# Attention output kept with channels on partitions: accumulators stored unfolded with inverse sums, halves added and normalised in the mixer

## The diff under test

Attention no longer transposes its accumulators: `out_t` goes to DRAM as it is, both halves (`store_a`, `store_b`), 576 columns a head. VectorE inverts the pair's sums, and they are stored one element each (`store_inverse`). The q load takes rows tile by tile, so that sums lie in token order. The mixer loads for each tile both halves and the inverse sums broadcast over 64 partitions, into two slots used in turn; GpSimd adds the halves (VectorE in batch 0) and multiplies, and the result is split directly, with no transpose. Tiles of batch b+1 are now split during `spatial(b)`, tile by tile (`X_TILES`).

```diff
-                    src[0:2 * MAIN].rearrange("(p t r) d -> p t r d", t=SHARED, r=2),
+                    src[0:2 * MAIN].rearrange("(t p r) d -> p t r d", t=SHARED, r=2),
...
-            def store(j):
-                sp.wait_ge(s["fold_evac"], 4 * j + 4)
-                sp.wait_ge(s["sums_moved"], 2 * j + 2)
...
+            def store_a(j):
+                sp.wait_ge(s["acc_evac"], 4 * j + 3)
+                for part in range(2):
+                    sp.dma_start(x_dram[j, part, 0], out_t[part * DH:(part + 1) * DH, 0:T]
+                                 ).then_inc(s["a_stored"], 16)
+
+            def store_b(j):
+                sp.wait_ge(s["acc_evac"], 4 * j + 5)
...
+            def store_inverse(j):
+                sp.wait_ge(s["inverse_ready"], j + 1)
...
+                        sp.dma_start(inv_dram[j, par, 0:MAIN].rearrange("(t p) -> p t", p=P), inverse[:, tiles]
+                                     ).then_inc(s["inverse_stored"], 16)
...
-            def fold(g):
-
-                for i, n in enumerate(FOLDS[g]):
-                    mm = nc.tensor.transpose(misc[:, i * P:(i + 1) * P], out_t[:, n * P:(n + 1) * P], ident)
-                mm.then_inc(s["fold_done"], 1)
...
+            def invert_sums(j):
+
+                dve.wait_ge(s["sums_moved"], 2 * j + 2)
+                dve.wait_ge(s["inverse_stored"], 64 * j + 1)
+                nc.vector.reciprocal(inverse[:], sums[:]).then_inc(s["inverse_ready"], 1)
...
+    X_TILES = ((0,), (1, 2), (3,), (4,))
+
+    def x_part(t, part):
+
+        return x_slots[:, t % 2, part, :, 0:rows_of(t)]
...
+    def load_inverse(eng, b, t):
+
+        rows = rows_of(t)
+        for par in range(2):
+            eng.dma_start(x_part(t, 2)[par * DH:(par + 1) * DH],
+                          inv_d[b, par, :, t * P:t * P + rows].unsqueeze(0).to_broadcast([DH, KD, rows])
+                          ).then_inc(x_loaded[t], 16)
...
+        def load_x(b, t):
+            rows = rows_of(t)
+            if t >= 2 or not (isinstance(b, int) and b == 0):
+                sp.wait_ge(s["x_lo"], QT * b + max(t - 1, 0))
+            for part in range(2):
+                sp.dma_start(x_part(t, part), xd[b, :, part, :, t * P:t * P + rows]).then_inc(x_loaded[t], 16)
+            if not (t < 2 and isinstance(b, int) and b == 0):
+                load_inverse(sp, b, t)
...
         def normalise_x(b):
-            pool.wait_ge(s["x_inverse"], b + 1)
-            pool.sem_inc(s["scatter_go"], 1)
             for t in range(QT):
-                rows = x_in[:, t, :, 1:P + 1].rearrange("p k (h d) -> p k h d", h=2)
...
+                if not (isinstance(b, int) and b == 0):
+                    pool.wait_ge(x_loaded[t], 64 * (b + 1))
+                    pool.sem_inc(s["scatter_go"], 1)
+                    nc.gpsimd.tensor_tensor(x_part(t, 0), x_part(t, 0), x_part(t, 1), ALU.add
+                                            ).then_inc(s["x_summed"], 1)
+                pool.wait_ge(s["x_summed"], QT * b + t + 1)
+                pool.sem_inc(s["scatter_go"], 1)
+                nc.gpsimd.tensor_tensor(x_part(t, 0), x_part(t, 0), x_part(t, 2), ALU.mult
+                                        ).then_inc(s["x_normed"], 1)
...
-        def turn_x(b, t):
...
-            for k in range(KD):
-                mm = nc.tensor.transpose(x_bank(t)[:, k * P:(k + 1) * P], x_in[:, t, k, 1:P + 1], ident)
-            mm.then_inc(s["x_turned"], 1)
...
-        def spatial(b, ms=range(KD)):
+        def spatial(b, ms=range(KD), more=True):
             for m in ms:
                 act.wait_ge(s["gated_ready"], KD * b + m + 1)
                 nc.scalar.copy(gate_h[:, m, 0:T], gated[m % 2][:]).then_inc(s["gate_hi"], 1)
+                for t in X_TILES[m] if more else ():
+                    x_high(b + 1, t)
```

More of the change, by code:

```diff
@@ L52 @@
 SKIP = 1 << 20
-XW = 2 * DH + 2
+X_COLS = 2 * 3 * KD * P
 GATE_BELOW = -1.5 * 2.0 ** -23
@@ L98, in shape_constants, with attention @@
     return c
-FOLDS = ((0, 1), (2, 3), (4, 5, 6), (7, 8))
-def attention(nc, ctx, q, k, v, x_dram, shape_consts, consts, consts_loaded, w_in, stage, win_h,
+def attention(nc, ctx, q, k, v, x_dram, inv_dram, shape_consts, consts, consts_loaded, w_in, stage, win_h,
               sorted_dram, filled):
@@ L145, in attention @@
     row_sum = sb("row_sum", [P, NT])
-    x_pair = sb("x_pair", [P, QT - 1, XW])
-    x_rest = sb("x_rest", [P, DH + 2])
+    sums = sb("sums", [P, NT])
+    inverse = sb("inverse", [P, NT])
     pad_row = sb("pad_row", [P, ROW])
@@ L194, in attention @@
         0: (None, ("prep", 1, 2)),
-        1: (("fold", 2), None),
-        2: (None, ("fold", 3)),
+        1: (None, None),
+        2: (None, None),
         3: (None, ("prep", 0, 0)),
@@ L199, in attention @@
         5: (None, ("prep", 0, 2)),
-        6: (("fold", 0), None),
+        6: (None, None),
         7: (None, ("prep", 1, 0)),
-        8: (("fold", 1), ("prep", 1, 1)),
+        8: (None, ("prep", 1, 1)),
     }
@@ L214, in extra @@
             return None
[L215 to L220, removed]
-            return None
-        pair = j - 1 if n < AHEAD else j
-        return job + (None, pair, "fold_evac", 4 * pair + job[1] + 1)
+        if n >= AHEAD and not after:
+            return None
+        pair = j + 1 if n >= AHEAD else j
+        return job + (pair, "prep_evac", prep_number(pair, *job[1:]) + 1)
     def extra_before(j, n, slot, before, after):
@@ L284, in load_v @@
                 sp.dma_start(v_nat[par][:], v_d[head]).then_inc(v_loaded[par], 16)
-            def store(j):
-                sp.wait_ge(s["fold_evac"], 4 * j + 4)
-                sp.wait_ge(s["sums_moved"], 2 * j + 2)
[L289 to L294, removed]
+            def store_a(j):
[6 more added lines that the diff above has]
+                for part in range(2):
+                    rows = slice(part * DH, (part + 1) * DH)
+                    sp.dma_start(x_dram[j, part, 1, :, MAIN:T], out_t[rows, T:T + REM]
+                                 ).then_inc(s["b_stored"], 16)
+                    sp.dma_start(x_dram[j, part, 1, :, 0:MAIN], out_t[rows, T + REM:2 * T]
+                                 ).then_inc(s["b_stored"], 16)
+            def store_inverse(j):
+                sp.wait_ge(s["inverse_ready"], j + 1)
+                with nc.allow_non_contiguous_dma(reason="a pair's thousand inverse sums, one element each"):
+                    for par in range(2):
+                        tiles = slice(par * (SHARED + 1), par * (SHARED + 1) + SHARED)
+                        sp.dma_start(inv_dram[j, par, 0:MAIN].rearrange("(t p) -> p t", p=P), inverse[:, tiles]
+                                     ).then_inc(s["inverse_stored"], 16)
+                        sp.dma_start(inv_dram[j, par, MAIN:T].rearrange("(p o) -> p o", o=1),
+                                     inverse[par * REM:(par + 1) * REM, SHARED:SHARED + 1]
+                                     ).then_inc(s["inverse_stored"], 16)
             for par in range(2):
@@ L303, in _ @@
                          ).then_inc(s["win_loaded"], 16)
-            sp.sem_inc(s["x_stored"], 1)
+            for stored in ("a_stored", "b_stored", "inverse_stored"):
+                sp.sem_inc(s[stored], 1)
             for par in range(2):
@@ L316, in pair @@
                 if before:
-                    store(j - 1)
+                    store_inverse(j - 1)
+                    store_b(j - 1)
                 if after:
@@ L323, in pair @@
                     load_kq(1, 2 * j + 5)
+                store_a(j)
+                if two_after:
                     sp.wait_ge(s["v_split"], 2 * j + 3)
@@ L331, in _ @@
             pair(PAIRS - 1, True, False, False)
-            store(PAIRS - 1)
-            sp.wait_ge(s["x_stored"], 48 * PAIRS + 1)
+            store_inverse(PAIRS - 1)
+            store_b(PAIRS - 1)
+            sp.wait_ge(s["a_stored"], 32 * PAIRS + 1)
+            sp.wait_ge(s["b_stored"], 64 * PAIRS + 1)
+            sp.wait_ge(s["inverse_stored"], 64 * PAIRS + 1)
         @block.gpsimd
@@ L482, in do_extra @@
                 pe.wait_ge(s[last[4]], last[5])
[L483 to L489, removed]
+                if m == 0:
+                    pe.wait_ge(s["split_done"], 2 * pair + what + 1)
+                prep(what, m)
             def score(n, c):
@@ L578, in tail @@
                     weigh(3, j, turn)
[L579 to L582, removed]
             walk(pe, step, tail)
@@ L615, in acc_out @@
                 a, b = GROUPS[g][0:2]
+                if g in (0, 2):
+                    stored, count = (("a_stored", 32), ("b_stored", 64))[g // 2]
+                    act.wait_ge(s[stored], count * pair + 1)
                 act.wait_ge(s["av_done"], 4 * pair + g + 1)
@@ L638, in step @@
                 job = extra(j, n, 1, before, after)
-                if job and job[0] == "prep":
+                if job:
                     prep_evac(job[3], job[1], job[2])
@@ L686, in _, with take_sums @@
```

(165 more changed lines are left out.)

35 lines of the change are left out of this document (4 added, 31 removed).

## The computation

```python
# attention: 4 x 8 heads, 1152 keys, 576 pooled queries, head size 64
scores = scale * np.matmul(q_pool, k.transpose(0, 1, 3, 2))
attn = np.exp(scores - np.max(scores, axis=-1, keepdims=True))
attn = attn / (np.sum(attn, axis=-1, keepdims=True) + 1e-09)
attn_out = np.matmul(attn, v)
x = attn_out.transpose(0, 2, 1, 3).reshape(4, 576, 512)
# mixer
h = np.maximum(x @ w_in, 0.0)
u, v = h[..., :512], h[..., 512:]
v_n = (v - mu) / np.sqrt(var + 1e-06)          # over the 512 channels
v_s = np.einsum('ts,bsd->btd', w_spatial, v_n) + b_spatial[None, :, None]
x = (u * v_s) @ w_out
# routing: one of 8 experts per token (argmax, or the expert of the token before)
out[b, s] = p[e] * (np.maximum(x[b, s] @ w1[e], 0.0) @ w2[e])
```

## Baseline

| | us |
|---|---|
| time, median of 3 | 1167.57 (1164.27 to 1168.78) |
| the profiled execution's own time | 1166.63 |
| its span | 1165.0, mean granted clock 0.978 |
| PE / weight loads / DVE / ACT / POOL busy | 1084.7 / 996.0 / 724.3 / 595.5 / 579.0 |

### One profiled run, no edit

How to read it: one execution, slowest core, us unless ns; L and a number is a source line. 1 busy time by engine, 2 the same in 40 slices (tenths; PEclk the granted TensorE clock), 3 DMA queues, 4 the chain that set the end, 5 groups by cost and what they waited for, 6 DMA issues and landing times.

```text
span 1165.0 us, 23422 instructions
## 1 busy us (share of the span) xinstructions
PE 1084.7 (93%) x7145; PEld 996.0 (85%) x7146; DVE 724.3 (62%) x1269; ACT 595.5 (51%) x1168; POOL 579.0 (50%) x733
## 2 busy tenths in 40 slices
PE   6999999999999999999599999999839999999997
PEld 5999999999999999999489988989837787777775
DVE  3888888888888888888444272735626632833522
ACT  3777777777778777777152323324304321613311
POOL 5889888888888888887320030210213301420310
PEclk9999999999999999999799999999959999999999
DMA  5455443354544334433330104020147412530110
GB/s 190 143 162 161 140 127 119 112 158 151 161 160 136 118 109 133 151 121 101 96 91 1 42 25 129 0 78 17 62 161 262 141 36 67 212 121 28 36 46 23
DMA packets 68158, 126.04 MB, mean 108 GB/s; under 512 B 8286, under 2 KB 19678, under 8 KB 68128
## 3 DMA queue, kind: packets, MB, share of 16 engines
q1 hardware_dynamic: 38768, 53.13, 14.9%
q10 hardware_dynamic: 23376, 52.59, 14.3%
q0 software_dynamic: 5984, 19.95, 4.8%
HBM read 69.29 MB, written 57.40 MB: 109 GB/s over the span
## 4 chain that ended last, share of the span: by engine, by line
PE 39%; DVE 5%; issue 3%; DMA 2%; ACT 1%; POOL 1%; DVEq 0%; SPq 0%; POOLq 0%; ACTq 0%
PE second_ps L1705 9%; PE wide L958 8%; PE first_ps L1697 8%; PE tall L958 5%; PE tall L1027 3%; PE smalls L1027 3%; PE ht_ps L1689 1%; DMA x_and_u<-moe_w 1%; DMA w_raw<-moe_w 1%; PE xt_ps L1682 1%; PE smalls L1098 1%; PE smalls L949 0%; DMA x_and_u<-x_heads 0%; DVE spatial_l L1843 0%; DVE val L1420 0%
## 5 line engine op out<-in xcount | busy, mean ns | idle before, releaser
L674 DVE TENSOR_SCALAR_CACHE_REDUCE probs<-scores 128x1152 f32<-128x1152 f32 x144 | 195.3, 1356 | 81.1 <-PE scores L496 81.0
L496 PE MATMUL scores<-k_t,q_t 128*128 128x384 f32 x960 | 198.7, 345 | 3.7 <-DVE q_t L679 1.9
L503 PE MATMUL ring<-consts,probs 128*128 128x128 f32 x1296 | 182.2, 274 | 1.1 <-DVE pt_l L726 0.9
L605 ACT ACTIVATE probs<-probs,neg_max 128x1152 f32<-128x1152 f32 x144 | 180.9, 1256 | 0.4 <-DVE probs L674 0.3
L643 ACT CAST pt_h<-ring 128x384 fp32r<-128x384 f32 x288 | 138.7, 482 | 80.2 <-PE ring L503 76.9
L521 PE MATMUL acc<-pt_h,v_parts 128*128 128x256 f32 (+1 forms) x576 | 171.0, 318 | 4.6 <-POOL pt_l L347 4.1
L496 PEld LDWEIGHTS scores<-k_t,q_t 128*128 128x128 f32 x960 | 164.5, 191 | 5.1 <-issue 2.3
L521 PE MATMUL acc<-pt_l,v_parts 128*128 128x256 f32 (+1 forms) x576 | 157.4, 295 | 0.0
L503 PEld LDWEIGHTS ring<-consts,probs 128*128 128x128 f32 x1296 | 151.5, 142 | 6.7 <-issue 3.2
L347 POOL TENSOR_TENSOR pt_l<-mid,pt_h 128x384 fp32r<-128x384 f32 x144 | 145.7, 1012 | 12.0
L726 DVE TENSOR_TENSOR pt_l<-ring,pt_h 128x384 fp32r<-128x384 f32 x288 | 145.6, 547 | 0.0
(11 more groups left out here) (241 smaller groups left out, 2463.4 us busy)
## 6 DMA issues: line engine op xcount, KB each, us to landing
sorted_tokens<-pad_row ACTq DMA_DIRECT2D x16, 2570.0 KB, 11.3
x_and_u<-moe_w POOLq DMA_DIRECT2D x10, 1024.0 KB, 7.6
k_nat<-k SPq DMA_DIRECT2D x32, 288.0 KB, 2.7
v_nat<-v SPq DMA_DIRECT2D x32, 288.0 KB, 4.8
q_nat<-q SPq DMA_DIRECT2D x32, 256.0 KB, 3.0
w_raw<-moe_w ACTq DMA_DIRECT2D x3, 2048.0 KB, 8.5
rows_in<-sorted_tokens SPq DMA_DIRECT2D x23, 257.0 KB, 2.6
x_heads<-x_pair SPq DMA_DIRECT2D x16, 260.0 KB, 2.2
```

What stands on the lines that cost most here:

```text
L496: mm = nc.tensor.matmul(scores[:, c, 0:CK], q_t[:, side, n + par], k_t[par][:, c * CK:(c + 1) * CK], start=(i == 0), stop=(i == len(terms) ...
L503: mm = nc.tensor.transpose(ring[c][:, i * P:(i + 1) * P], probs[n % 3][:, c, i * P:(i + 1) * P], ident)
L605: nc.scalar.activation(probs[n % 3][:], probs[n % 3][:], ACT.Exp, bias=neg_max[:, n % 3:n % 3 + 1], scale=-1.0, accum_out=row_sum[:, n:n + ...
L674: nc.vector.tensor_scalar(probs[n % 3][:], scores[:, :, 0:CK], -0.5 * DH ** -0.5, None, ALU.mult, ALU.min, accum_out=neg_max[:, n % 3:n % ...
```

## A guess before measuring

TensorE was taken to bound attention and the mixer's later batches. 1167.6 - 16 (attention transposes) - 6.6 (mixer transposes) - 1 (hand-over) + 6 (stalls) = 1150 us, range 1140 to 1162.

## Measured

Change in run time: +2.4%.

The changed kernel takes 1194.37 us (median of four, 1191.4 to 1200.36) against 1166.8 us: a ratio of 1.0237, 95% interval 1.0214 to 1.0259. The forecast was 1150 us and faster.

The account below looks back on a forecast made before the run.

Parts of the forecast that it names:

- The transposes removed from attention, 144 at 0.11 us, 16 us: Attention, TensorE: nine transposes a pair go, 144 in all at 0.11 us each, about 16 us, all on the path.
- Attention should keep this whole gain: Attention: larger stores and single-element writes were expected to cost nothing, so the whole gain of about 16 us stays.
- the mean DMA share was 0.44: Attention: DMA share of 0.44, cited with early-issued loads as the sign that larger stores and single-element writes fit.
- The hand-over, 1 us gained: Attention's end to mixer: fold and its evacuation go, three times the bytes are loaded; taken as 1 us gained.
- the chain of tile loads: Mixer, two slots: tile 2 loads only after tile 0 is split; issues, landing and two GpSimd passes make 6.8 us.
- 2 us of stall a batch: Mixer, batches 1 to 3: the chain between tiles stalls each batch an estimated 2 us, 6 us in all.
- a net of 0.6 us gained: Mixer, batches 1 to 3: 6.6 us gained from 60 removed transposes, set against 6 us of stall.
- The other term, 2.2 us gained a batch for 20 transposes: Mixer: the 20 transposes of each batch go; 60 in batches 1 to 3 are 6.6 us gained.
- The strongest way to the other side: Mixer: contended loads take twice as long, TensorE stalls 10 us in three batches, clock drops; 1174 us; slower had chance 0.07.
- The fall of the clock after a stall: Mixer, TensorE: clock drops to its lower level for some time after each stall; part of the 1174 us case.

## Looking back

### Why the prediction was wrong

**Main cause: the inverse sums are stored one element each, 1152 four-byte writes a pair, and these jam the DMA engines.** Stored instead as rows by way of one small transpose, everything else of the change kept and every number in its place, the kernel takes 1169.78 us instead of 1194.37 and attention ends at 542.5 us instead of 560.2. That is 24.6 of the 27.6 us lost against the kernel before. The forecast was missed by more, 44 us: with two splits in the mixer also moved behind the relus that free TensorE's banks, another 15.6 us go, and the kernel stands at 1154.21 us, 4 us above the 1150 forecast.

**The transposes removed from attention, 144 at 0.11 us, 16 us: right.** Without the element writes attention ends 15 to 19 us earlier than before (542.5 with the sums turned into rows, 539.1 with them stored as rows in another order, against 557.7 us), and TensorE is busy for 465 of 470 us.

**"Attention should keep this whole gain": the step that failed.** The prediction expected attention to pay nothing for the single-element writes, since the mean DMA share was 0.44 and loads are issued early. That share had been read with other transfers, and it did not tell the price of these. After the writes the engines moved 68 GB/s at a recorded share of 1.08; transfers on either hardware queue landed late (the fill of the sorted-token buffer on ScalarE's queue 24.9 us instead of 11.3, q loads 12.6 instead of 3.0), the DMA share of attention rose to 0.81, and TensorE was idle for 21 us of 490 instead of 4. As many writes added alone to the kernel before cost 271 us, eleven times as much, because there the store behind them is waited for in every pair.

**The hand-over, 1 us gained: wrong, by the same cause.** From attention's last product to the mixer's first it grew by 4.9 us: from the last store's issue to the first load 570.38 - 562.40 = 8.0 us pass. With the sums turned into rows these are 547.75 - 544.87 = 2.9 us, and the whole hand-over is 16.6 us (15.4 with the rows in another order), about the 16.3 us of before: what the missing fold saves and what the tripled load costs about cancel.

**The mixer: mechanism right, size wrong.** The prediction saw ScalarE standing in the chain of tile loads ahead of the relu, and gave 2 us of stall a batch, a size that it did not derive. The gaps were 5.96, 5.41 and 4.24 us. The chain itself, forecast at 6.8 us a tile, took 8.3 us for tile 2 of batch 2 (702.48 to 710.80 us), and not only ScalarE's but also VectorE's gates, for which ScalarE waits, stood behind it. After such a gap the products ran slower: in batch 2, TensorE having been idle for 5.41 us, the next 4.1 us had a granted clock of 0.52, the lower of its two levels (1.2 of 2.4 GHz), and what followed had full clock again. Value products of one batch before, the same after, and the slow stretch in it:

```profile
695.37:711.52 16.15, 15.47 (x74) 12.25 (x72) 6.84 (x11) 6.37 (x10) 4.38 (x4) 1.00 0.55 157
```

```profile
710.68:731.84 21.16, 15.75 (x63) 12.53 (x61) 9.90 (x18) 6.47 (x10) 10.21 (x10) 0.84 0.57 149
```

```profile
721.70:725.80 4.10, 4.08 (x10) 3.24 (x11) 1.20 (x2) 0.37 (x1) 2.93 (x4) 0.52 1.02 271
```

Twelve transposes left this stretch, and TensorE is busy for just as long in it, since the clock took back what they had cost. In all the batches lost 14.7 us there and won 4.2 us in gates and spatial, where the forecast had a net of 0.6 us gained. Moving two splits of each batch behind the relus, on ScalarE and VectorE, brought back 12.7 us of the whole time (15.6 us with the sums already stored as rows). The other term, 2.2 us gained a batch for 20 transposes, was too small: in batch 1 of the run with the relus first, which has no gap, the value products took 13.6 us against 16.2 before, and gates and spatial took 2.1 us less, together 4.6 us. Batch 0, not priced in the forecast, lost another 4.1 us, and about as much in every run with the change; the cause was not tried.

**The strongest way to the other side** was named as contention for the mixer's loads, 1174 us. The contention came, but in attention and from the writes; the mixer's loads landed in 3.6 us. The fall of the clock after a stall, which it also named, did come.

**What stays open.** The runs do not separate the writes' number from their size: 128 rows of 36 bytes cost nothing that shows, 1152 pieces of 4 bytes cost 24.6 us. Nor do they show how a jam among transfers makes VectorE start 1.7 us after TensorE's scores, a wait in which no transfer has a part by the program. The records say only that TensorE's signal came late: its semaphore update stands at 243.43 us, 1.7 us after the scores' end, where without the writes no update is later than 0.02 us. Those waits are gone when the writes are.

The Trainium skill, "DMA: Bandwidth & Descriptors", section "Rules for kernel authors", says that a strided last dimension becomes one descriptor per element and should be made contiguous; the trace agrees, with 35614 packets under 512 bytes against 18511 when the sums go as rows. The same page of the Trainium skill, "Queues, rings and completion order", says that a transfer's semaphore is written only after every earlier write of that DMA engine, across its queues; the fill on the other queue landing at 24.9 us, instead of 12.0 with the sums as rows, is in line with that, but no run here separates this from longer packets on that queue.

### What to carry to other kernels

Look at the pieces of a store and not only at its bytes: here 4.6 KB a pair in single elements held up both hardware queues, and making rows of them was cheap (one transpose a pair, 0.27 us in the records, and a copy). A share of busy time below one half is no licence for another kind of transfer; ask also what waits for the transfer that is issued behind it. And where an in-order engine takes up a chain of loads, put the instruction that frees another engine's bank ahead of it: the two repairs together turn this change from 2.4% slower into 1.1% faster.

### What the runs showed of the hardware that was not expected

The jam shows on another queue than the one that causes it. The queue that issues the element writes shows the same share of DMA time with them and with the sums as rows (21.0% and 21.6%), while the other hardware queue, with about the same packets and bytes, shows 27.3% against 14.9%: its packets are recorded twice as long. The page lines of the run with the sums in rows:

```profile
q1 hardware_dynamic: 77552, 66.69, 21.6%
q10 hardware_dynamic: 24992, 55.22, 14.9%
```

A q load in pieces of 512 bytes instead of 2 KB cost next to nothing: 3.2 us to landing in the run with the sums in rows, against 3.0 in the kernel before.
